# Token-sum rests moved to VectorE two steps later, sums redistributed over the fold steps, and the end of the rational layer reordered

## The edit

At the end of the rational layer: the first eight turns of w3 stand ahead of the last three output products instead of behind the first of them; the rounding of the last but one G stands ahead of the last reciprocal guess; VectorE does the quotient of the last but one tile ahead of the last `cubic_end`; the rest of the last G is taken by VectorE (`g_rest_last`) instead of GpSimd. In the fold: the 16 rests of the token sums are taken by VectorE, two fold steps after their sums, instead of by GpSimd; the 28 sums, two in each of fourteen steps before, are now spread as 2, 3, 1, 2, 1, 3, 1, 3, 1, 3, 1, 3, 1, 3; the last operation of the first pair of weights (`pair_last`, `last_hi`) stands one step later; and ScalarE rounds the sums one step after they are made.

```diff
@@ -231,6 +231,7 @@
         g_ready = sem("g_ready")
         g_hi = sem("g_hi")
         g_lo = sem("g_lo")
+        g_last = sem("g_last")
         out_done = sem("out_done")
         y_hi = sem("y_hi")
         y_whole = sem("y_whole")
@@ -372,7 +373,10 @@
                 if c == 0:
                     pe.wait_ge(wo_lo, f + 1)
 
-                pe.wait_ge(g_lo, n + 1)
+                if n < LAST - 1:
+                    pe.wait_ge(g_lo, n + 1)
+                else:
+                    pe.wait_ge(g_last, 1)
                 gh, gl = (G[:, n % 2, e, :] for e in range(2))
                 for m in quarters:
                     if n == 0 and m == 2:
@@ -393,11 +397,10 @@
             for n in range(EARLY + 1, LAST):
                 product_in(pe, mm, n)
                 product_out(n - LAG)
+            transpose_w3(0)
+            transpose_w3(1)
             for n in range(LAST - LAG, LAST):
                 product_out(n)
-                if n == LAST - LAG:
-                    transpose_w3(0)
-                    transpose_w3(1)
 
         def hidden(act, n):
 
@@ -458,10 +461,13 @@
                     hidden(act, n + 1)
                 if n == 4:
                     round_x(UNITS - 1)
+                if n == LAST - 1:
+                    round_g(act, n - 1)
                 reciprocal_guess(act, n)
                 if EARLY_W <= n < NF:
                     split_hi(n, OL, OH, wo_hi)
-                round_g(act, n - 1)
+                if n < LAST - 1:
+                    round_g(act, n - 1)
                 if n % NF == 1 and n > NF:
                     y_rounded(n // NF - 1)
                 if 0 <= n - W4_AT < NF2:
@@ -514,11 +520,14 @@
                 if n % NF == 2 and n > NF:
                     y_rest(n // NF - 1)
                 newton_second(dve, n - 1)
-                cubic_end(dve, n)
+                if n < LAST - 1:
+                    cubic_end(dve, n)
                 quotient(dve, n - 1)
+            cubic_end(dve, LAST - 1)
             newton_first(dve, LAST - 1)
             newton_second(dve, LAST - 1)
             quotient(dve, LAST - 1)
+            g_rest_last(dve)
             for n in range(2):
                 w3_rest(dve, n)
             y_rest(NCH - 1)
@@ -546,6 +555,11 @@
             pool.wait_ge(g_hi, n + 1)
             nc.gpsimd.tensor_tensor(G[:, n % 2, 1, :], TT[:, n % 4, :], G[:, n % 2, 0, :].bitcast(F32),
                                     ALU.subtract).then_inc(g_lo, 1)
+
+        def g_rest_last(dve):
+            dve.wait_ge(g_hi, LAST)
+            nc.vector.tensor_tensor(G[:, (LAST - 1) % 2, 1, :], TT[:, (LAST - 1) % 4, :], G[:, (LAST - 1) % 2, 0, :].bitcast(F32),
+                                    ALU.subtract).then_inc(g_last, 1)
 
         def rational_pool(pool, x_lo):
             def split_w_in_lo(f):
@@ -573,7 +587,6 @@
                     x_lo(UNITS - 1)
                 if 0 <= n - W4_AT < NF2:
                     w4_rest(n - W4_AT)
-            g_rest(pool, LAST - 1)
 
 
 
@@ -652,6 +665,12 @@
         def pair_blocks(f):
 
             return RAWF[:, f % 2].rearrange("p (x j) n -> p x j n", j=2)
+
+        SUMS_STEP = (0, 0, 2, 3, 1, 2, 1, 3, 1, 3, 1, 3, 1, 3, 1, 3)
+
+        def sums_of(n):
+
+            return range(sum(SUMS_STEP[:n]), sum(SUMS_STEP[:n + 1]))
 
         def result_bank(t):
 
@@ -766,9 +785,9 @@
                 act.wait_ge(y_sum, SUMS_BLOCK * (2 * s + j) + SUM_AT[i])
                 nc.scalar.copy(sum_place(s, j, i, 0), YS[:, i, :]).then_inc(y_sum_hi, 1)
 
-            def sums_rounded(step):
-
-                for at in (2 * step, 2 * step + 1):
+            def sums_rounded(n):
+
+                for at in sums_of(n):
                     q_, i = at // SUMS_BLOCK, at % SUMS_BLOCK
                     if i + 1 in SUM_AT:
                         sum_hi(q_ // 2, q_ % 2, SUM_AT.index(i + 1))
@@ -828,12 +847,11 @@
                     pair_hi(0)
                 if n == 7:
                     sums_hi(0)
-                if n == 10:
+                if n == 11:
                     last_hi(0)
-                if n > 2:
-                    sums_rounded(n - 3)
+                sums_rounded(n - 1)
             fold_hi(NF2 - 1)
-            sums_rounded(FOLDS - 3)
+            sums_rounded(FOLDS - 1)
             for f in range(NF2):
                 middles(f, 0)
                 if f + 1 < NF2:
@@ -870,6 +888,19 @@
 
                 dve.wait_ge(y_sum, SUMS_BLOCK * (2 * s + j) + after)
                 nc.vector.tensor_tensor(YS[:, to, :], x, y, ALU.subtract).then_inc(y_sum, 1)
+
+            def sum_lo(s, j, i):
+
+                dve.wait_ge(y_sum_hi, 4 * (2 * s + j) + LO_AT[i])
+                nc.vector.tensor_tensor(sum_place(s, j, i, 1), YS[:, i, :], sum_place(s, j, i, 0).bitcast(F32),
+                                        ALU.subtract).then_inc(y_sum_lo, 1)
+
+            def sum_rests(n):
+
+                for at in sums_of(n):
+                    q_, i = at // SUMS_BLOCK, at % SUMS_BLOCK
+                    if i + 1 in SUM_AT:
+                        sum_lo(q_ // 2, q_ % 2, SUM_AT.index(i + 1))
 
             def sum_step(at):
 
@@ -947,11 +978,14 @@
                     fold_rest(dve, n // 2 - 1)
                 if n == 5:
                     pair_sums(0)
-                if n == 9:
+                if n == 10:
                     pair_last(0)
-                sum_step(2 * (n - 2))
-                sum_step(2 * (n - 2) + 1)
+                sum_rests(n - 2)
+                for at in sums_of(n):
+                    sum_step(at)
             fold_rest(dve, NF2 - 1)
+            sum_rests(FOLDS - 2)
+            sum_rests(FOLDS - 1)
 
             for f in range(NF2):
                 combine_first(f, 0)
@@ -973,13 +1007,6 @@
                                     ALU.subtract).then_inc(fc_free, 1)
 
         def bilinear_pool(pool):
-            def sum_lo(s, j, i):
-
-                q_ = 2 * s + j
-                pool.wait_ge(y_sum_hi, 4 * q_ + LO_AT[i])
-                nc.gpsimd.tensor_tensor(sum_place(s, j, i, 1), YS[:, i, :], sum_place(s, j, i, 0).bitcast(F32),
-                                        ALU.subtract).then_inc(y_sum_lo, 1)
-
             def pair_lo(f):
                 pool.wait_ge(w12_hi, 3 * f + 1)
                 nc.gpsimd.tensor_tensor(SW[:, f % 2, 1, A11:A22 + 1], pair_blocks(f), SW[:, f % 2, 0, A11:A22 + 1].bitcast(F32),
@@ -1004,15 +1031,9 @@
                 pool.wait_ge(mid_added, 2 * n + 1)
                 nc.gpsimd.tensor_tensor(MID[:, 1, :], MID[:, 1, :], MID[:, 2, :], ALU.add).then_inc(mid_added, 1)
 
-            for q_ in range(4):
-                for i in range(4):
-                    sum_lo(q_ // 2, q_ % 2, i)
-                    if q_ == 0 and i == 3:
-                        pair_lo(0)
-                    if q_ == 1 and i == 0:
-                        sums_lo(0)
-                    if q_ == 1 and i == 3:
-                        last_lo(0)
+            pair_lo(0)
+            sums_lo(0)
+            last_lo(0)
             for f in range(NF2):
                 add_middle(f, 0)
                 if f + 1 < NF2:
```

## What the kernel has to compute

```python
# attention: 2 x 8 heads, 768 tokens, head size 64, masked to equal clusters -> x (1536 x 512)
# rational layer (d_ff 2048)
h = x @ w_in
g = (a0 + a1*h + a2*h**2 + a3*h**3) / (1 + |b0|*|h| + |b1|*h**2 + 1e-6)
y = g @ w_out
# bilinear layer (d_ff 1024)
out = ((y @ w1) * (y @ w2) @ w3) @ w_out2
```

## The kernel as it stood

| | |
|---|---|
| time, median of 3 runs | 747.78 us (747.55 to 748.24) |
| the profiled execution | 748.09 us; its span 746.3 us |
| TensorE (PE) busy, granted clock | 723.7 us, 97%; 0.991 |
| VectorE (DVE) / ScalarE (ACT) / GpSimd (POOL) busy | 67% / 57% / 49% |
| chain that ended last, by engine | PE 90%, DVE 3%, SP queue 2%, DMA 2% |
| busy in 520 to 540 us of the span (20 us): PE, DVE, ACT, POOL | 19.59, 18.18, 9.45, 12.14 us |
| busy in 540 to 560 us: PE, DVE, ACT, POOL | 18.80, 15.94, 7.90, 8.68 us |
| rest of G on POOL (line 547), 48 times | 1.30 us each |

### Its profile

How to read it: one execution, slowest core, us unless ns; L and a number is a source line. 1 busy time by engine, 2 the same in 40 slices (tenths; PEclk the granted TensorE clock), 3 DMA queues, 4 the chain that set the end, 5 groups by cost and what they waited for, 6 DMA issues and landing times.

```text
span 746.3 us, 12733 instructions
## 1 busy us (share of the span) xinstructions
PE 723.7 (97%) x4849; PEld 593.2 (79%) x4849; DVE 499.5 (67%) x797; ACT 422.8 (57%) x750; POOL 363.4 (49%) x275
## 2 busy tenths in 40 slices
PE   4899999999999999999999999999999999999998
PEld 2567777777767788888888888878779999998886
DVE  6888888888855577677767777675985564543211
ACT  4366667766646888877767677773433323323221
POOL 5058788787885647642222224441545566451000
PEclk9699999999999999999999999999999999999999
DMA  7334645545421352000000033003101101000111
GB/s 153 70 94 115 158 120 148 147 112 146 110 55 36 115 161 69 0 1 1 0 1 1 0 113 112 2 7 122 41 29 29 29 29 47 11 1 17 55 43 56
DMA packets 66876, 47.75 MB, mean 64 GB/s; under 512 B 30528, under 2 KB 59136, under 8 KB 66816
## 3 DMA queue, kind: packets, MB, share of 16 engines
q1 hardware_dynamic: 66816, 46.95, 22.7%
HBM read 28.35 MB, written 3.15 MB: 42 GB/s over the span
## 4 chain that ended last, share of the span: by engine, by line
PE 90%; DVE 3%; SPq 2%; DMA 2%; issue 1%; ACT 1%; POOL 0%; DVEq 0%; ACTq 0%
PE psum L1135 88%; PE psum L1140 1%; DVE psum L1652 1%; DMA OPS<-OPS 1%; SPq L1074 1%; DMA BQS<-NMT 1%; DMA RAWQK<-in_k 1%; PE psum L669 1%; DVE YS L872 1%; SPq L1034 0%; DVE MROW L1652 0%; DVE WT L685 0%; DVE YS L866 0%; ACT P L1431 0%; ACT WC L762 0%
## 5 line engine op out<-in xcount | busy, mean ns | idle before, releaser
L547 POOL TENSOR_TENSOR G<-TT,G 128x512 fp32r<-128x512 f32 x48 | 62.4, 1300 | 151.5 <-ACT G L432 151.5
L1817 POOL TENSOR_TENSOR PSUMS<-PSUMS,P 128x768 f32<-128x768 f32 x64 | 108.2, 1691 | 17.0 <-ACT P L1431 9.1
L1431 ACT ACTIVATE P<-psum 128x768 f32<-128x768 f32 x96 | 76.3, 809 | 47.0 <-PE psum L1135 46.5
L1652 DVE TENSOR_REDUCE psum<-psum 128x1 f32<-128x768 f32 x90 | 86.4, 960 | 20.1 <-PE psum L1135 19.1
L1135 PE MATMUL psum<-G,WSPLIT 128*128 128x512 f32 x360 | 86.6, 390 | 1.1 <-POOL G L547 1.1
L1135 PE MATMUL psum<-XT,WSPLIT 128*128 128x512 f32 x360 | 86.5, 389 | 0.0
L477 DVE SCALAR_TENSOR_TENSOR HH<-UU,ABSB,psum 128x512 f32<-128x512 f32 x48 | 35.9, 747 | 69.0 <-ACT TT L410 69.0
L1135 PEld LDWEIGHTS psum<-G,WSPLIT 128*128 128x128 f32 x360 | 67.4, 188 | 15.5 <-POOL G L547 1.5
L1135 PEld LDWEIGHTS psum<-XT,WSPLIT 128*128 128x128 f32 x360 | 67.6, 188 | 14.0
L1135 PE MATMUL psum<-P,V 128*32 128x194 f32 x1536 | 76.0, 332 | 0.1
L1135 PE MATMUL psum<-XT,SW 128*128 128x384 f32 x384 | 71.7, 334 | 0.0
(11 more groups left out here) (133 smaller groups left out, 1427.9 us busy)
## 6 DMA issues: line engine op xcount, KB each, us to landing
W3R<-in_moe_w SPq DMA_DIRECT2D x8, 512.0 KB, 3.8
RAWF<-in_moe_w SPq DMA_DIRECT2D x16, 256.0 KB, 3.3
RAWQK<-in_q SPq DMA_DIRECT2D x16, 192.0 KB, 3.1
RAWQK<-in_k SPq DMA_DIRECT2D x16, 192.0 KB, 3.9
BQS<-OPS SPq DMA_DIRECT2D x16, 192.0 KB, 2.8
OPS<-OPS SPq DMA_DIRECT2D x16, 192.0 KB, 3.0
V<-in_v SPq DMA_DIRECT2D x16, 192.0 KB, 2.6
XT<-XH SPq DMA_DIRECT2D x64, 48.0 KB, 2.0
```

The lines of the kernel that those rows point to most:

```text
L547: nc.gpsimd.tensor_tensor(G[:, n % 2, 1, :], TT[:, n % 4, :], G[:, n % 2, 0, :].bitcast(F32), ALU.subtract).then_inc(g_lo, 1)
L1431: nc.scalar.activation(P32[:, (2 * u + n) % 4, :, 0:QS].rearrange("p (x y) n -> p x y n", x=2), score_banks(u, n).rearrange("p x (y n) -> ...
L1652: nc.vector.tensor_reduce(rows[:, n:n + 1], maxima_banks(u, n), AX.XY, ALU.max).then_inc(sm_free, 1)
L1817: nc.gpsimd.tensor_tensor(total, P32[:, (2 * u) % 4, :, 0:QS] if n == 1 else total, P32[:, (2 * u + n) % 4, :, 0:QS], ALU.add).then_inc(p_ ...
```

## A guess before measuring

The prediction took TensorE, busy 97% of the span, to bound the kernel, so only its own gaps could be won back. From 747.8 us it took 0.6 us at the rational layer's end and 1.9 us in the folds: 745.3 us, range 744.2 to 747.0.

## Timing with the edit

The kernel needs nearly the same time, 0.42% less.

| | before | changed |
|---|---|---|
| time, median of 6 runs | 748.00 us (747.53 to 748.33) | 744.86 us (743.99 to 745.80) |
| ratio, 95% interval | | 0.9958 [0.9945, 0.9971] |
| the profiled execution, its span | 748.09, 746.3 us | 743.99, 742.2 us |
| last four output products and eight turns, up to the first fold | 13.22 us | 12.83 us |
| sixteen folds, up to the first bilinear product | 53.66 us | 51.75 us |

What follows compares the result with a forecast made beforehand.

Steps and rivals of the forecast that it cites:

- The bound: Whole kernel: TensorE sets the end, busy 97% of the span; nothing behind the folds gives the gain back.
- The mechanism: Folds: VectorE's two-SBUF-operand sums take 1.17 us beside GpSimd's sum rests, 0.65 us in a quieter group; near 0.55 us after.
- The fold's term: Sixteen folds: with the sum rests on VectorE most of TensorE's waits for the W3 rest go, -1.9 us.
- The waits before: Folds before the change: fifteen steps take 50.79 us, an undisturbed step 3.22 us, so waits cost about 2.5 us.
- What stays: Folds: the weight-pair-sum step and those beside GpSimd's remaining pair rests keep perhaps 0.6 us of waits.
- The argument by work per pair of steps: Folds, VectorE: odd step 3.4 us, even about 2.2 us; a pair needs 5.6 of 6.44 us, so most waits go.
- The end of the rational layer, 0.6 us: Last output products up to the folds: turns fill TensorE's wait and the next two products get rests as early, -0.6 us.
- the 0.8 us of the forecast: Before the third product from the end: the moved turns fill about 0.8 us of TensorE's 1.11 us wait for GpSimd.
- VectorE's quicker last rest: Last G: its chain starts about 0.7 us later; a rest near 0.68 us instead of 1.3 us gives that back.
- The way to the other side: Folds: sums stay at 0.92 us, rests cost as much, a pair takes 7.6 us; time about 750 us.
- the right sign: Whole kernel: faster by over 0.2% had chance 0.79, within 0.2% 0.15, slower 0.06.

## Afterwards

### Why the prediction was right

The forecast was 745.3 us with a range of 744.2 to 747.0, by the sum 747.8 - 0.6 - 1.9. Measured were 744.86 us against 748.00, and 744.85 against 747.12 when both were run again. **The main cause is in the folds:** GpSimd's sixteen rests of the token sums no longer hold up VectorE's sums, and the sums are spread so that the rest of w3, for which TensorE waits, is never far behind. That took the folds from 53.66 to 51.75 us, 1.9 of the 2.3 us that the stretches explain; with this part alone the kernel ran in 745.89 us against 747.44.

- *The bound.* That TensorE sets the end and that nothing behind the folds gives the gain back held to 0.02 us: from the first bilinear product to the end 185.14 us before and 185.12 us after.
- *The mechanism.* That GpSimd's rests slow VectorE's sums was read from a mean of 1.17 us for sums beside GpSimd's rests and 0.65 us for a quieter group of the same shape, and put at 0.55 us once the rests are on VectorE. They take 0.555 us. When sixteen unused GpSimd subtractions were added to the changed kernel, VectorE's rests went from 0.64 to 1.01 us and TensorE waited 5.1 us for VectorE instead of 1.1 us. By the ends of the instructions the delay is a wait for the other engine's whole instruction: VectorE operations beside GpSimd's of 1.60, 2.42 and 2.80 us all ended 0.41 to 0.42 us behind them, while operations with a PSUM operand kept 0.68 us. The Trainium skill ("SBUF — State Buffer", section "Who interferes with whom") calls it an exclusive lock, and these rows agree.
- *The fold's term, 1.9 us.* The size was right, 1.91 us, but by two misses that cancel. The waits before were put at 2.5 us, from fifteen steps of 3.22 us, but the first of these takes 3.08 us and the last, which has no turns in it, some 2.8 us; the version without a listed fold wait takes 50.6 us, so they were 3.1 us. What stays was put at 0.6 us; it is 1.15 us by the same version, nearly all of it one wait of 1.09 us, where GpSimd's two rests of the first weight pair (2.42 and 1.60 us) hold up VectorE in a step with three sums and a rest.
- *The argument by work per pair of steps* (5.6 of 6.44 us, hence it fits) is the weak step. The total decides little. The same work with two sums in every step took 57.98 us for the folds, 4.3 us more than before, because two sums then stood between GpSimd's pair rests and the rest of w3: a wait of 2.87 us, and behind it TensorE at half clock (12 matmuls in 5.49 us instead of 3.0). With those two pair rests on VectorE it took 52.71 us. And the spread alone, with the sum rests left on GpSimd, gave 53.60 us: nothing. The gain needs both halves, which the forecast didn't say.
- *The end of the rational layer, 0.6 us,* is the term that was mis-sized: it is 0.4 us (13.22 to 12.83; with this part alone the kernel ran in 746.54 us against 747.44). The turns fill 0.77 us of the gap ahead of the third-last product, the 0.8 us of the forecast. But the three products behind lose 0.38 us of it, not 0.2 us: they take 8.82 us in place of 8.44 us, since the second-last starts right when GpSimd's rest ends and the last right when VectorE's does. The claim that VectorE's quicker last rest gives back what the last chain loses falls short. That rest ends 9.88 us after the start of the four products now (502.38 - 492.50) and 9.75 us before (504.03 - 494.28); before, the turns stood among the products and hid it, now the last product waits for it. The turns alone gave 0.12 us, all but the turns 0.00 us, both 0.39 us.
- *The way to the other side,* 750 us if sums and rests stay slow on VectorE, did not come, because the sums ran at 0.59 us on average (16.5 us for 28) and not at 0.92 us. But the sign hung on the placement: two others of the same operations gave 747.73 and 750.20 us, against 747.44 us for the kernel before. The argument by total work does not tell the 750.20 us from this one, so that much of the right sign is luck.
- *The 0.8 us beyond the sum.* The first comparison showed 3.1 us and the stretches explain 2.3 us. The second gave 2.3 us, with the same 744.85 us for the changed kernel: the kernel before stood at 748.00 us in the first and at 747.12 to 747.46 us in the three later ones. The part of the program ahead of the change differs from execution to execution, and the first comparison had it in its favour by luck. In thirteen profiles with the code ahead of that point unchanged, the last four output products began anywhere from 492.50 us to 494.75 us, while the stretches behind agreed within 0.04 us for the same code. Part of that spread is there early: one matmul group of the attention stage starts anywhere from 50.97 to 53.01 us. The stretch from there to the last output products varies too, from 441.4 to 442.7 us. What makes either difference (the first load, the granted clock, which was 0.60 to 0.88 from 20 to 40 us) was not tried.

**A better version.** With the sums spread 2, 5, 1, 1, 1, 1, 2, 3, 1, 3, 1, 3, 1, 3, so that the step beside GpSimd's pair rests has one sum instead of three, the folds wait no more (50.6 us) and the kernel takes 743.48 us against 744.85 us for the changed kernel on the same chip and 747.12 us before.

### What to carry to other kernels

Before moving work between VectorE and GpSimd, look at the means of equal shapes: where VectorE operations with two SBUF operands take 0.55 us in one group and 1.2 us in another, see whether they end just behind GpSimd's instructions. If they do, moving GpSimd's work to VectorE can cost VectorE nothing: here it took seventeen more operations and was busy 0.9 us less. Then count the queue, not the total: what stands between one instruction that TensorE waits for and the next, step by step, with each overlapping GpSimd instruction at its full length. Here the same total, placed in two ways, took 51.75 and 57.98 us. And when a gain is below 1 us in 750, compare stretches of the timeline between two fixed points; they repeated to 0.04 us here where whole times scatter by 1 to 2 us.

### What the runs showed of the hardware that was not expected

- A wait of TensorE can cost twice. Behind a wait of 2.87 us the granted clock was 0.50 (1.2 GHz) for some 6 us and one fold took 5.49 us instead of 3.0. Behind a wait of 2.58 us in another kernel it stayed at 1.00, and behind one of 2.59 us in a third the fold took 4.58 us. So the length of the wait alone does not tell. The Trainium skill ("TensorE: Matmul & The Clock Gate", section "What's actually happening") says that the default state is throttled and that activity releases it; here the clock fell only where TensorE had been idle and came back while it worked, which agrees, and when exactly it falls stays open.
- VectorE's wait is for the whole GpSimd instruction, whatever its own size: a sum of 0.55 us beside a GpSimd rest of 128 x 1024 took 2.74 us. The same rest on VectorE took 1.22 us instead of 2.41 us.
- GpSimd seems to wait as well: in the kernel before most of its rests of the sums took either 1.00 to 1.02 us or 1.32 to 1.33 us. One that started at 516.69 us, 0.11 us into a sum of VectorE that had 0.44 us to go, took 1.32 us. That this is the same wait the other way round was not tried.
